# Attention and two MLPs on one core: the matmuls for the row maxima contract over 64 rows instead of 128

## The diff under test

The chunks of the maxima that `max_chunk` computes (heads 1 to 15, counted from 0; every head but the first) take only partitions 64 to 127 of `q1` and `kh`, the rounded queries and the rounded keys. The contribution of the queries' rests to the maxima is thereby left out; the scores themselves keep it. Nothing else is changed: the same count of matmuls, the same 384 columns each, the same places.

```diff
                 if j == 0:
                     pe.wait_ge(kh_spread, 64 * (n + 1))
                     pe.wait_ge(q1_spread, 64 * (n + 1))
-                pe.matmul(pm[:, at % 2, 0:MC], q1[:, n % 3, t * P:t * P + P], kh[n % 3][:, c * MC:c * MC + MC],
+                rows = slice(D, 2 * D)
+                pe.matmul(pm[:, at % 2, 0:MC], q1[rows, n % 3, t * P:t * P + P], kh[n % 3][rows, c * MC:c * MC + MC],
                           start=True, stop=True).then_inc(m_filled, 1)
```

## What the kernel has to compute

```python
q_pool = q.reshape(B, H, S // 2, 2, D).mean(axis=3)
scores = (1 / sqrt(D)) * q_pool @ k.T
scores = scores - scores.max(axis=-1)      # any number near the row's maximum serves
attn = exp(scores); attn = attn / (attn.sum(axis=-1) + 1e-09)
x = (attn @ v)                              # (B, H, S/2, D) -> tokens x 512
h = x @ w_in0;  x = (h * tanh(softplus(h))) @ w_out0
h = x @ w_in1;  return elu(h) @ w_out1
```

## Where the time went without the edit

| what | before |
|---|---|
| time, median of 2 runs | 660.99 us (660.88 to 661.09) |
| span of the profiled execution | 659.6 us |
| TensorE matmul busy | 651.3 us, 99%, 4028 matmuls |
| VectorE busy | 408.1 us, 62% |
| ScalarE busy | 397.4 us, 60% |
| GpSimd busy | 401.8 us, 61% |
| TensorE's granted clock | 1.00 of full speed throughout |

### Profiler output for the unedited kernel

The page is one execution under the profiler, slowest core; times in us unless marked ns, Lnnn a source line. Parts: engine busy times, 40 slices in busy tenths (PEclk is TensorE's granted clock), DMA queues, the critical chain, the costliest instruction groups (busy, mean ns, idle before and its releaser), DMA issues.

```text
span 659.6 us, 12301 instructions
## 1 busy us (share of the span) xinstructions
PE 651.3 (99%) x4028; PEld 640.3 (97%) x4028; DVE 408.1 (62%) x642; ACT 397.4 (60%) x740; POOL 401.8 (61%) x354
## 2 busy tenths in 40 slices
PE   8899999999999999999999999999999999999998
PEld 7799999999999999999999999999999999999997
DVE  8787888888887853878688767874433232223222
ACT  7888989888988887667465447764433222222220
POOL 6677797979788684989645455986344422222221
PEclk9999999999999999999999999999999999999999
DMA  6656766675576511312200001222212010001001
GB/s 179 184 154 179 192 181 180 179 213 169 160 188 173 149 44 43 83 65 80 49 0 0 0 16 49 81 65 64 65 65 65 17 48 0 0 0 48 1 1 48
DMA packets 35365, 57.32 MB, mean 87 GB/s; under 512 B 7467, under 2 KB 12662, under 8 KB 35318
## 3 DMA queue, kind: packets, MB, share of 16 engines
q1 hardware_dynamic: 35318, 56.72, 30.4%
HBM read 33.29 MB, written 2.40 MB: 54 GB/s over the span
## 4 chain that ended last, share of the span: by engine, by line
PE 93%; DMA 2%; DVE 2%; SPq 1%; ACT 1%; issue 1%; POOL 0%; DVEq 0%; ACTq 0%
PE pH L586 10%; PE py L601 10%; PE pH L585 10%; PE py L600 10%; PE py L602 10%; PE pH L587 10%; PE pm L500 6%; PE po L529 6%; PE ps L514 6%; PE po L530 5%; PE po L531 5%; PE ps L515 5%; DVE part_max L862 1%; SPq L327 1%; DMA k_pack<-kP 1%
## 5 line engine op out<-in xcount | busy, mean ns | idle before, releaser
L1140 POOL TENSOR_TENSOR gl<-fg,gh 128x384 fp32r<-128x384 f32 x96 | 97.3, 1013 | 162.0 <-ACT gh L794 158.5
L868 DVE TENSOR_REDUCE part_max<-pm 128x1 f32<-128x384 f32 x225 | 117.4, 549 | 29.6 <-PE pm L500 28.6
L971 DVE RECIPROCAL fr<-fd 128x384 f32<-128x384 f32 x48 | 122.5, 2552 | 19.2 <-ACT fd L779 18.2
L586 PE MATMUL pH<-xl,win_h 128*128 (+1 forms) x384 | 128.3, 334 | 0.0
L587 PE MATMUL pH<-xh,win_l 128*128 (+1 forms) x384 | 128.3, 334 | 0.0
L585 PE MATMUL pH<-xh,win_h 128*128 (+1 forms) x384 | 128.3, 334 | 0.0
L602 PE MATMUL py<-gh,wout_l 128*128 128x384 f32 x384 | 128.3, 334 | 0.0
L600 PE MATMUL py<-gh,wout_h 128*128 128x384 f32 x384 | 128.3, 334 | 0.0
L601 PE MATMUL py<-gl,wout_h 128*128 128x384 f32 x384 | 128.3, 334 | 0.0
L1073 POOL TENSOR_TENSOR pl<-p,ph 128x576 fp32r<-128x576 f32 x64 | 91.3, 1433 | 39.5 <-ACT p L703 39.5
L697 ACT ACTIVATE ph<-ps 128x576 fp32r<-128x576 f32 x144 | 93.6, 650 | 27.3 <-PE ps L515 23.7
(11 more groups left out here) (86 smaller groups left out, 1266.4 us busy)
## 6 DMA issues: line engine op xcount, KB each, us to landing
kh<-k_hi SPq DMA_DIRECT2D x58, 144.0 KB, 3.1
w_raw<-w_in SPq DMA_DIRECT2D x32, 256.0 KB, 2.7
w_raw<-w_out SPq DMA_DIRECT2D x32, 256.0 KB, 2.6
q_raw<-qT SPq DMA_DIRECT2D x16, 288.0 KB, 3.1
k_pack<-kP SPq DMA_DIRECT2D x16, 288.0 KB, 3.2
v_raw<-v SPq DMA_DIRECT2D x16, 288.0 KB, 3.6
kl<-k_pack SPq DMA_DIRECT2D x32, 144.0 KB, 2.4
q<-q SPq DMA_DIRECT2D x16, 144.0 KB, 2.5
```

What stands on the lines that cost most here:

```text
L586: pe.matmul(out, hi, xb, start=False, stop=False)
L868: dve.tensor_reduce(part_max[:, par, j:j + 1], pm[:, at % 2, 0:MC], AX.X, ALU.max).then_inc(m_read, 1)
L971: dve.reciprocal(fr[:, b, :], fd[:, b, :]).then_inc(r_ready, 1)
```

## A guess before measuring

The prediction took TensorE, busy 99%, to bound the kernel where the change acts. To 661 us it added 348 shape changes x 0.10 us for late weight loads, 35 us, giving 696 us, range 659 to 735.

## On the chip

The edit cost 9.5% of the run time.

The changed kernel took 723.43 us, the median of two executions (720.78 and 726.09), against 660.99 us: a ratio of 1.0945, 95% interval 1.0921 to 1.0968. The two executions differ in the clock: 720.78 us belongs to a mean granted clock of 1.00, 726.09 us to 0.991. The profile is of the first, with a span of 718.8 us against 659.6 us: 59.2 us more.

What follows compares the result with a forecast made beforehand.

Steps and rivals of the forecast that it cites:

- the likeliest case: At each of 348 shape changes around the attention's chunks, a late weight load of 0.10 us: 35 us more, 696 us.
- no change of the time at all: Half-height weight loads in the attention are taken ahead as before, so the time stays near 661 us; chance 0.40.
- TensorE sets the time in the attention: Where the chunks act, TensorE is busy 99% and VectorE only 62%, so TensorE's gains or losses go straight into the time.
- The stream pays for columns, not rows: In the chunks, 384 columns still take about 0.17 to 0.20 us; the halved contraction is credited with nothing.
- The cost sits in the change of shape: Between chunks and full-height matmuls the array's shape changes about 348 times, at 0.10 to 0.27 us each.
- A late weight load costs 0.10 us: At a shape change, weights loaded only late make the matmul take 0.40 us for the usual 0.30.
- the term for the drain: At each shape change, waiting also for the earlier matmul's end would add up to 0.17 us.
- the case with it: Full drains at all 348 shape changes, late load and wait together 0.27 us each: up to 94 us more.
- the sum's own full case: The sum's upper end: 348 shape changes at 0.27 us each for full drains, up to 94 us above 661.

## Afterwards

### Why the prediction was right in kind, and where its sum fell short

The kernel took 723.4 us where 696 us had been forecast, within the stated range of 659 to 735 us. It was slower by 9.4%, where the likeliest case had 5%. That case was 661 us plus 0.10 us for each of 348 changes between full-height and half-height matmuls; 0.40 had been given to no change of the time at all.

The main cause: a chunk over 64 rows uses the array at half height, all its neighbours at full height, and each of the 348 changes of shape costs about 0.195 us of a TensorE that has none to spare. At such a change the next weights are not loaded ahead: their load starts 0.22 us after the start of a 288-column matmul, near that matmul's end, where the next matmul itself would otherwise have started after 0.13 (0.09 us lost), and then the matmul waits for its own load (0.40 us long instead of 0.30, 0.10 us lost). There are 174 runs of chunks, of mostly one or two in a row between full-height matmuls; each has two changes, 0.39 us. With the same 225 chunks in 129, 174 and 208 runs the 64-row kernel took 703.3, 720.8 and 734.2 us at full clock, 0.39 us for each run more.

Point by point:

- TensorE sets the time in the attention: right. It was 99% busy before and after; the first weight load of the MLPs moved from 256.9 to 316.1 us, which is practically the whole difference of the two profiled spans, 59.2 us.
- The stream pays for columns, not rows, so the halved contraction is worth nothing: right. With 96 rows in the chunks the kernel took 661.8 us, in all matmuls of the attention's main loops 661.1 us, against 661.2 us. At one and the same clock, 288 columns took 0.24 us with 64 rows and with 128.
- The cost sits in the change of shape: right. The Trainium skill, "TensorEngine Tiling (Array Packing)", Key Properties, says that switching the tiling mode drains TensorE; the traces agree, with the weight load held back to about 0.07 us before the recorded end of the matmul in flight. With 96 rows instead of 64, 225 matmuls among ones of 128 rows, the kernel took 661.8 us: not every difference in rows is a change of shape. The number of changes, counted from the chunk tables as about 348, was right too.
- A late weight load costs 0.10 us: right, 0.40 us against 0.30 for the first matmul behind a change. The place from which the price was read was no singular one: 24 matmuls of the scores and the product with the values last 0.40 us in the trace of before, 178 in that of after.
- The step that was off is the term for the drain. The likeliest case left out the wait for the end of the earlier matmul and had 348 x 0.10 = 35 us; the case with it took the whole wait, 0.17 us, and had 94 us. It is 0.09 us: a full wait behind a matmul of 288 columns would be 0.29 less 0.13, 0.16 us, and the load starts 0.07 us before that recorded end. 348 x (0.10 + 0.09) = 66 us. The kernel before already lost some 6 us to late loads and waits of its own at the same places, which no longer show: its 126 runs of one cost 0.462 us in the mean and 0.443 in the median, its 48 longer ones, counted as runs of two, 0.689 and 0.613. That leaves about 60 us.
- The range held in part by luck: its upper end, 735 us, lies below the sum's own full case of 661 + 94 = 755 us, without a reason given.
- The remaining 1 to 5 us of single executions were not foreseen: they go with the granted clock. Seven executions of the changed kernel gave 720.8 us at a mean clock of 1.00 (two), 722.3 to 722.5 at 0.998 (three) and 726.1 at 0.991 (two). In a kernel with 32 rows, whose two executions took 725.9 and 726.3 us at 0.990, the stretch is seen: 20 to about 33 us at half clock. In the changed kernel itself only an execution without it was profiled.

What would have made the forecast better: the rows bounded the wait for the earlier matmul between nothing and 0.17 us, and the sum took its lowest value as the likeliest with no row to say so. The middle, 0.085 us, would have given 661 + 348 x 0.185 = 725 us; that this is near the measured time is luck as far as the rows go, since nothing in them pointed to the middle.

### What to carry to other kernels

Cutting a matmul's contraction to 64 rows saves no TensorE time; where its neighbours use the full height, it costs 0.39 us for each stretch of such matmuls, as stretches of one and of two showed alike. Count the changes of shape, not the matmuls. Half height can pay where matmuls of both halves lie together: the second of a pair then cost nothing (0.17 us of 384 columns saved), so against 0.39 us for the two changes it takes about three pairs in one stretch to come out ahead. That is an estimate; no run had more than two such pairs in a stretch, and the clock has to hold too. Contractions over 96 and over 128 rows could be mixed here at next to no cost (0.5 us for 225 of them).

### What the runs showed of the hardware that was not expected

- The granted clock fell with the matmuls' height, not with how busy TensorE was. With all matmuls of the attention's main loops at 64 rows TensorE was busy 100% of the time between 40 and 300 us and the clock stood at 0.50 from about 18 us to the end of the attention (839 us in all); with chunks and scores at 64 rows and the product with the values at 128 likewise (919 us). With all at 96 rows it was 1.00 (661 us). With the chunks alone at 64 rows it was 1.00 but for 7 to 14 us from about 19 us on, in some executions. What exactly is counted, and whether it is the rows in use or the shape, was not tested.
- A change of shape costs more at half clock: 0.30 us instead of 0.195. A narrower tile costs no more than a half-height one: with 32 rows in the chunks the kernel took 726.1 us at a mean clock of 0.990, the one with 64 rows 726.1 at 0.991.
- The two halves of the array run side by side: two chunks on different halves took 0.44 us together, as one does. The Trainium skill, "TensorEngine Tiling (Array Packing)", Key Properties, says that tiles operate independently; the trace agrees.
- The weight load of 128 columns took 183 ns with 64 rows and 188 with 128. The Trainium skill, "TensorE: Matmul & The Clock Gate", LDWEIGHTS (loading the stationary operand), says that its time goes by the columns and not by the contraction; the trace agrees within 5 ns.
